# Attention on TensorE with 64-row score matmuls, grouped state and value matmuls, and five tasks per chunk

**Profiler page.** How to read it: one execution, slowest core, us unless ns; L and a number is a source line. 1 busy time by engine, 2 the same in 40 slices (tenths; PEclk the granted TensorE clock), 3 DMA queues, 4 the chain that set the end, 5 groups by cost and what they waited for, 6 DMA issues and landing times.

```text
span 1035.1 us, 16390 instructions
## 1 busy us (share of the span) xinstructions
PE 976.8 (94%) x5682; PEld 930.4 (90%) x5682; DVE 689.9 (67%) x989; ACT 443.1 (43%) x862; POOL 371.6 (36%) x317
## 2 busy tenths in 40 slices
PE   3678889999999999999999999999999999999996
PEld 2457778999989999899999999999999999999996
DVE  7869989989889889799889566333433343333332
ACT  2225545455454454454554675332323333333332
POOL 6635556666567666666656430000000000000000
PEclk9669999999999999999999999999999999999998
DMA  5234322121121321221212442010101010100000
GB/s 178 102 109 128 128 64 75 52 84 54 51 88 61 101 78 53 66 74 51 86 52 66 149 127 79 1 47 1 47 1 46 0 46 0 46 12 34 24 1 26
DMA packets 16941, 64.21 MB, mean 62 GB/s; under 512 B 2144, under 2 KB 2144, under 8 KB 16864
## 3 DMA queue, kind: packets, MB, share of 16 engines
q1 hardware_dynamic: 16864, 63.24, 18.3%
HBM read 51.44 MB, written 9.44 MB: 59 GB/s over the span
## 4 chain that ended last, share of the span: by engine, by line
PE 85%; DVE 7%; issue 4%; POOL 1%; DMA 1%; ACT 1%; DVEq 0%; SPq 0%; ACTq 0%; POOLq 0%
PE acc L897 37%; PE hid L886 36%; PE att L849 4%; PE att L865 3%; PE att L860 3%; PE att L874 2%; DVE decay L660 1%; DVE w_lo L739 1%; DVE g_lo L751 1%; PE att L830 1%; DVE act_c L784 1%; DVE decay L629 1%; DVE state L728 0%; PE att L836 0%; PE att L837 0%
## 5 line engine op out<-in xcount | busy, mean ns | idle before, releaser
L886 PE MATMUL hid<-x_hl,w_hi 128*128 128x384 f32 x1536 | 391.4, 335 | 8.1 <-DMA x_hl<-x_last 5.0
L886 PEld LDWEIGHTS hid<-x_hl,w_hi 128*128 128x128 f32 x1536 | 278.1, 188 | 9.2 <-DMA x_hl<-x_last 5.3
L897 PE MATMUL acc<-g_hi,w_hi 128*128 128x384 f32 x768 | 268.5, 350 | 8.4 <-DVE g_lo L751 5.9
L886 PE MATMUL hid<-x_hl,w_lo 128*128 128x384 f32 x768 | 257.4, 335 | 0.0
L897 PE MATMUL acc<-g_hi,w_lo 128*128 128x384 f32 x768 | 257.1, 335 | 0.0
L897 PE MATMUL acc<-g_lo,w_hi 128*128 128x384 f32 x768 | 256.9, 335 | 0.0
L788 DVE TENSOR_TENSOR act_r<-hid,act_r 128x384 f32<-128x384 f32 x128 | 71.4, 558 | 244.8 <-ACT act_r L576 244.8
L476 POOL TENSOR_TENSOR act_r<-act_r,act_c 128x384 f32<-128x384 f32 x128 | 142.1, 1110 | 151.7 <-ACT act_c L582 150.3
L576 ACT ACTIVATE act_r<-hid 128x384 f32<-128x384 f32 x128 | 63.0, 492 | 259.5 <-PE hid L886 259.5
L751 DVE TENSOR_TENSOR g_lo<-act_r,g_hi 128x384 fp32r<-128x384 f32 x256 | 164.7, 643 | 3.8 <-ACT g_hi L556 3.1
L897 PEld LDWEIGHTS acc<-g_hi,w_hi 128*128 128x128 f32 x768 | 144.2, 188 | 19.0 <-DVE g_lo L751 9.3
(11 more groups left out here) (70 smaller groups left out, 924.5 us busy)
## 6 DMA issues: line engine op xcount, KB each, us to landing
rkw<-in_rkw SPq DMA_DIRECT2D x25, 770.0 KB, 4.9
vv<-in_v SPq DMA_DIRECT2D x26, 512.0 KB, 3.6
stage<-in_weights SPq DMA_DIRECT2D x32, 384.0 KB, 3.1
x_scratch<-acc_out SPq DMA_DIRECT2D x8, 576.0 KB, 3.0
rkw<-x_scratch SPq DMA_DIRECT2D x8, 576.0 KB, 4.0
out<-acc_out SPq DMA_DIRECT2D x8, 576.0 KB, 3.1
x_hl<-x_last SPq DMA_DIRECT2D x16, 144.0 KB, 3.7
rkw<-in_rkw SPq DMA_DIRECT2D x1, 512.0 KB, 3.6
```

The costliest lines, as they stand in the source:

```text
L886: last = nc.tensor.matmul(h_ps[f % 2][:, 0:N], w, x[:, kc, part, :], start=kc == 0 and n == 0, stop=kc == KC - 1 and n == 2)
L897: last = nc.tensor.matmul(acc_ps[m][:, 0:N], w, g[:, f % WR, :], start=f == 0 and n == 0, stop=f == FS - 1 and n == 2)
```

**Timings so far.**

| what | value |
|---|---|
| median of 3 runs | 1035.61 us (1034.04 to 1036.46) |
| span of the profiled execution | 1035.1 us |
| PE busy | 976.8 us (94%) |
| PE weight loads busy | 930.4 us (90%) |
| VectorE busy | 689.9 us (67%) |
| ScalarE busy | 443.1 us (43%) |
| GpSimd busy | 371.6 us (36%) |
| score matmuls, L849 | 192 passes, 54.1 us |
| value matmuls, L865 | 368 passes, 40.7 us |
| state matmuls, L860 | 152 passes, 37.9 us |
| state update matmuls, L874 | 184 passes, 27.2 us |

**Reference program.**

```python
for t in range(S):                                   # attention, per batch and head
    cur = einsum('bhd,bhe->bhde', u[None] * kt, vt)
    y[:, :, t] = einsum('bhd,bhde->bhe', rt, state + cur)
    state = wt[:, :, :, None] * state + einsum('bhd,bhe->bhde', kt, vt)
...
h = x @ w_in                                         # first MLP
g = where(h >= 1, h, where(h <= -1, 0, (h + 1) ** 2 / 4))
x = g @ w_out
...
h = x @ w_in2                                        # second MLP
out = (h / (1 + exp(-1.702 * h))) @ w_out2
```

**Change tried.** The block-diagonal copy of the queries goes, with the ScalarE operations that fill it and its clearing at the start. Scores become one task AA of eight matmuls, one per head, that contract over that head's 64 rows; the two heads of a pair write to two PSUM banks. YY issues all four state matmuls first and then all eight value matmuls. UU becomes eight matmuls of 64 columns, one per head, instead of four of 128 columns. The chunk has five tasks, so that the 15 steps carry one task each, and VectorE's preparations for the next chunk are dealt to other tasks (decays to TK, queries to DG); the masking of both score banks follows AA. The diff's core:

```diff
-TASKS = 6
+TASKS = 5
-TK, DG, AA0, AA1, YY, UU = range(TASKS)
+TK, DG, AA, YY, UU = range(TASKS)
+BANK = {TK: 0, DG: 1, YY: 1, UU: 2}
+AA_BANKS = (2, 0)
-CONSTS = 7
+CONSTS = 6
...
 # GpSimd
-                        nc.gpsimd.memset(r_bd[:, :, :, :], 0.0).then_inc(consts, 1)
...
 # ScalarE
-                    def spread(t, c):
-                        b = t.parity(c)
-                        wait(act, consts, CONSTS)
-                        wait(act, r_dec_done, t.chunk(c + 1))
-                        wait(act, aa_done, t.chunk(c) * 2)
-                        for hh in range(2):
-                            rows = slice(hh * HP, (hh + 1) * HP)
-                            nc.scalar.activation(r_bd[rows, :, hh, :], pairs(r_dec[b][rows, :]), ACT.Copy
-                                                 ).then_inc(r_bd_done, 1)
...
 # VectorE
-                        if t is START and task == TK and c < CPT - 1:
-                            decays(t, c + 1)
-                            queries(t, c + 1)
+                        if task == TK:
+                            if t is not START:
+                                decays(t, c + 1)
+                            elif c < CPT - 1:
+                                decays(t, c + 1)
+                                queries(t, c + 1)
...
                         elif task == DG:
...
                             if t is not START:
-                                decays(t, c + 1)
-                        elif task in (AA0, AA1):
-                            half = task - AA0
-                            wait(dve, aa_done, t.chunk(c) * 2 + half + 1)
+                                queries(t, c + 1)
+                        elif task == AA:
+                            wait(dve, aa_done, t.chunk(c + 1))
                             wait(dve, y_done, t.chunk(c))
-                            nc.vector.tensor_tensor(pairs(a_sb[:, half, :]), pairs(bank[:, :]),
-                                                    before[:, :, :].to_broadcast([P, NJ, C]), ALU.mult).then_inc(a_ready, 1)
-                            if t is not START and half == 0:
-                                queries(t, c + 1)
-                            elif t is not START:
+                            for hh in range(2):
+                                nc.vector.tensor_tensor(pairs(a_sb[:, hh, :]), pairs(x_ps[AA_BANKS[hh]][:, :]),
+                                                        before[:, :, :].to_broadcast([P, NJ, C]), ALU.mult).then_inc(a_ready, 1)
+                            if t is not START:
                                 inverses(t, c + 1, 0)
...
 # TensorE
-                        elif task in (AA0, AA1):
-                            half = task - AA0
-                            wait(pe, r_bd_done, t.chunk(c + 1) * 2)
-                            if half == 0:
-                                wait(pe, state_ready, t.chunk(c) * 2)
-                            else:
-                                wait(pe, k_nat_ready, t.chunk(c + 1))
-                            for jj in range(NJ // 2):
-                                j = half * (NJ // 2) + jj
-                                last = nc.tensor.matmul(bank[:, jj * 2 * C:(jj + 1) * 2 * C], k_dec[b][:, j * C:(j + 1) * C],
-                                                        r_bd[:, j, :, :].rearrange("p h c -> p (h c)"), start=True, stop=True)
+                        elif task == AA:
+                            wait(pe, r_dec_done, t.chunk(c + 1))
+                            wait(pe, state_ready, t.chunk(c) * 2)
+                            wait(pe, k_nat_ready, t.chunk(c + 1))
+                            for j in range(NJ):
+                                cols = slice(j * C, (j + 1) * C)
+                                for hh, rows in enumerate(HEADS):
+                                    last = nc.tensor.matmul(x_ps[AA_BANKS[hh]][:, cols], k_dec[b][rows, cols],
+                                                            r_dec[b][rows, cols], start=True, stop=True)
                             last.then_inc(aa_done, 1)
                         elif task == YY:
...
+                            first = t.restarts(c)
+                            if not first:
+                                for j in range(NJ):
+                                    cols = slice(j * P, (j + 1) * P)
+                                    nc.tensor.matmul(bank[:, cols], state[:, j, :], r_dec[b][:, cols], start=j == 0, stop=False,
+                                                     skip_group_check=True)
                             for j in range(NJ):
                                 cols = slice(j * P, (j + 1) * P)
-                                if not t.restarts(c):
-                                    nc.tensor.matmul(bank[:, cols], state[:, j, :], r_dec[b][:, cols], start=True, stop=False,
-                                                     skip_group_check=True)
-                                for hh in range(2):
+                                for hh, rows in enumerate(HEADS):
                                     h = 2 * j + hh
-                                    a = a_sb[:, h // NJ, (h % NJ) * C:(h % NJ + 1) * C]
-                                    last = nc.tensor.matmul(bank[hh * HP:(hh + 1) * HP, cols],
-                                                            vv[b][:, NT + h * HP:NT + (h + 1) * HP], a,
-                                                            start=t.restarts(c), stop=True, skip_group_check=True)
+                                    last = nc.tensor.matmul(bank[rows, cols], vv[b][:, NT + h * HP:NT + (h + 1) * HP],
+                                                            a_sb[:, hh, cols], start=first and j == 0, stop=True,
+                                                            skip_group_check=True)
                             last.then_inc(y_done, 1)
                         elif task == UU:
-                            wait(pe, a_ready, t.chunk(c) * 2 + 1)
+                            wait(pe, a_ready, t.chunk(c + 1) * 2)
                             for j in range(NJ):
-                                cols = slice(j * P, (j + 1) * P)
-                                last = nc.tensor.matmul(bank[:, cols], k_nat[:, cols],
-                                                        vv[b][:, NT + j * P:NT + (j + 1) * P], start=True, stop=True)
+                                to = slice(j * HP, (j + 1) * HP)
+                                for hh, rows in enumerate(HEADS):
+                                    h = slice((2 * j + hh) * HP, (2 * j + hh + 1) * HP)
+                                    last = nc.tensor.matmul(x_ps[BANK[UU]][rows, to], k_nat[:, h],
+                                                            vv[b][:, NT + h.start:NT + h.stop], start=j == 0, stop=True,
+                                                            skip_group_check=True)
                             last.then_inc(u_done, 1)
```

More of the change, by code:

```diff
@@ L132, in build @@
         r_dec = [sb(f"r_dec{n}", [P, NT]) for n in range(2)]
-        r_bd = sb("r_bd", [P, NJ, 2, C])
         k_dec = [sb(f"k_dec{n}", [P, NT]) for n in range(2)]
@@ L189, in program @@
             rk_lo_done = sem("rk_lo_done")
-            r_bd_done = sem("r_bd_done")
-            done = [sem(f"task{n}_done") for n in (TK, DG, AA0, YY, UU)]
+            done = [sem(f"task{n}_done") for n in range(TASKS)]
             tk_done, dg_done, aa_done, y_done, u_done = done
@@ L414, in keys @@
                         wait(pool, rkw_loaded[b], (t.nth_of_parity(c) + 1) * 16)
-                        wait(pool, aa_done, (t.chunk(c) - 1) * 2)
+                        wait(pool, aa_done, t.chunk(c) - 1)
                         wait(pool, inv_done, t.chunk(c + 1) * 2)
@@ L461, in attend @@
                             check_decays(t, c)
-                        if task == (TK if t is START else AA0):
+                        if task == (TK if t is START else AA):
                             products(t, c + 1)
@@ L530, in attend @@
                             wait(act, u_done, t.chunk(c))
-                            nc.scalar.activation(k_nat[:, :], x_ps[TK % XBANKS][:, :], ACT.Copy).then_inc(k_nat_ready, 1)
-                        elif task == (DG if t is START else AA1) and not (t is START and c == CPT - 1):
+                            nc.scalar.activation(k_nat[:, :], x_ps[BANK[TK]][:, :], ACT.Copy).then_inc(k_nat_ready, 1)
+                        elif task == (DG if t is START else AA) and not (t is START and c == CPT - 1):
                             products_hi(t, c + 1)
                         elif task == YY:
-                            if not (t is START and c == CPT - 1):
-                                spread(t, c + 1)
                             if c == 0:
@@ L596, in _ @@
                         products_hi(START, 0)
-                        spread(START, 0)
                     else:
@@ L645, in queries @@
```

(50 more changed lines are left out.)

**Predicted.** Nearly full TensorE was taken to bound the kernel until VectorE runs out of slack. 1035.6 us less 37 of savings plus 11 given back for waits gave 1010 us, range 998 to 1025.

**Outcome.** Change in run time: +0.97%.

| | before | after |
|---|---|---|
| median | 1034.82 us (1033.95 to 1036.46, 4 runs) | 1043.64 us (1042.03 to 1044.25, 4 runs) |
| span of the profiled execution | 1035.1 us | 1040.5 us |
| TensorE busy | 976.8 us | 951.8 us |
| span less TensorE busy | 58.3 us | 88.7 us |

The ratio of after to before is 1.0097 (95% interval 1.0076 to 1.0118): the change makes the kernel slower by about 9 us, where 1010 us was forecast. In the profiled executions TensorE did get rid of 25.0 us of busy time, but it stands idle for 30.4 us more.

The account below looks back on a forecast made before the run.

Parts of the forecast that it names:

- Matmul savings: Per chunk: output 1.14 us saved in 18 chunks, scores 0.60 in 21 if row halves overlap, state update 0.
- The start: START at half the clock: shorter groups and dropped spreading save about 4 us, less the second masking on the chain.
- The term for new waits: VectorE at about 96% busy, and value matmuls waiting for two back-to-back maskings, give back 11 us of the savings.
- The strongest way to the other side: Row halves not overlapping and costlier narrow updates (10 us), plus stalls over 1 us per chunk: 1041 us; slower 0.08.
- The premise: Where the change acts, TensorE is busy 58.24 of 60 us: removed matmul time shortens the run until VectorE lacks slack.

**Why the prediction was wrong.**

The forecast was 1010 us (998 to 1025), faster; the kernel took 1043.64 us, 0.97% slower than before. The main cause: merging the two score tasks put ScalarE's conversion of the u term (rk_hi) into the same task as GpSimd's two products that it converts. GpSimd needs about 2.9 us for them behind its MLP work, and ScalarE stood about 4.0 us (at most 4.3) in its queue for them in each chunk, 76.2 us in 19 chunks where it had been 23.1 in 20. The hidden activation that TensorE's next matmuls depend on stood behind that wait. With the conversion alone moved one task later the kernel took 1004.97 us, 39 us less than 1043.64, and 2.8% less than the kernel before the change. With GpSimd's following instruction (rk_lo) moved alone it took 1043.74 us.

- **Matmul savings (forecast: 1.14 us per chunk in the output, 0.60 in the scores because matmuls in opposite row halves overlap, 0 in the state update): the mechanism was right, the sizes nearly.** Measured from a group's first pass to the down-projection behind it, the output group fell from 3.15 to 2.22 us (0.93 saved in each of 18 chunks, 16.7 us), the scores from 1.74 to 1.20 (0.54 in each of 21, 11.3 us), and the update from 0.89 to 0.73 (3.4 us in all). Together that is 31.4 us, where 33 were forecast. With the change of tile ahead of the group, 0.10 us each in scores and update, it is about 27 us. In the output 2.01 us were forecast, state and value passes added up. The 0.21 us above that lie between the first state pass and the first value pass: 1.08 us, where the forecast counted 0.87 for eight passes. The change of tile stands there; how much of the 0.21 us is due to it was not separated. The Trainium skill, page "TensorEngine Tiling (Array Packing)", section "Tiling Modes", says that changing the tiling mode drains the engine, while different tiles run in parallel. This case's trace agrees in its times: eight changes of tile in the interleaved group cost 0.93 us more than two, and 16 passes with 64 rows, which would need 1.74 us one by one at 0.11, took 1.20.
- **The start (forecast: 4 us saved): right.** The first hidden matmul begins at 62.3 us where it began at 67.3.
- **The term for new waits (forecast: VectorE's work is unchanged, its load and the two maskings back to back give back 11 us): this is the step that failed.** It looked for a new limit in the busy shares, and checked VectorE alone. The wait that grew was ScalarE's for GpSimd, which the forecast put at nothing: the time in which TensorE was not busy grew by 30.4 us, and 25.1 of these went again when the conversion alone was moved. The whole diff shows it: products at task AA0 and their conversion at AA1 before, both at AA after. In the trace of the kernel before GpSimd takes 2.6 us for the two products (323.93 to 326.53 us), from which the wait could have been estimated. What the forecast did count was too large: with the conversion moved, VectorE's load, the back-to-back maskings and everything else added 5.3 us to the time in which TensorE was not busy (58.3 to 63.6), where 11 were given back.
- **The strongest way to the other side was named wrongly.** It was said to be row halves that do not overlap, with VectorE late: 1041 us. The time came near to that number by chance, on a different route: the row halves overlap, and TensorE's wait for the output's masked scores was only 4.4 us between 100 and 560 us.
- **The balance.** TensorE's busy time fell by 25.0 us, and the rest of the span grew by 30.4 (58.3 to 88.7). With the conversion moved, busy time is 939.1 us and the rest 63.6, in a span of 1002.7; busy time is then 37.7 us below that of the kernel before, where 37 were forecast. Against the kernel after, 25.1 us of the 37.8 us of span come from idle time and 12.7 from busy time. An estimate from the mean granted clocks (0.973 over 1040.5 us, 0.976 over 1002.7) puts about 4 of the 12.7 us down to the lower clock; the kernel after shows 0.94 and 0.97 in two 60 us windows (from 100 and from 280 us) where the kernel before shows 1.00. The rest of the 12.7 us stays open.

The premise that matmul time removed from a nearly full TensorE shortens the run until VectorE is out of slack held only in part. In the kernel before, grouping the output matmuls alone took 20.2 us off TensorE's busy time and 8 us off the total (1026.72 us), with VectorE busy for 387.3 of the 420 us from 100 to 520 us (92%). Why the old order of tasks let only 8 of 20 us through was not taken further. In the kernel after, interleaving the state and value matmuls of the output again put 16.2 us back on; the span stayed as it was (1040.7 against 1040.5 us), and the median rose by 3.2 us to 1046.82.

**What to carry to other kernels.**

When a change merges or deals out pipeline stages anew, list for each engine which instruction hands over to which, in which stage it stood before and in which it stands after: a producer and its consumer on another engine that come into the same stage put the producer's whole time into the consumer's queue, ahead of everything that stands behind it. Busy shares don't show whose wait it is; the sign in this profile was that no engine was busier in the stretch and the time was longer. A consumer whose result isn't needed soon (rk_hi is used in task DG of the next chunk, four tasks later) is better put a stage behind its producer: here that was worth 39 us of 1044.

**What the runs showed of the hardware.**

Two matmul streams with 64 contraction rows each, in opposite row halves and different PSUM banks, overlap as those with 64 output columns do: 1.20 us for 16 fp32 passes of 128 columns against 1.13, where 0.11 us for each would make 1.74. A group of such half tiles starts 0.27 us behind the full-tile pass before it, where another full tile starts 0.17 us behind it.

Idle time can cost twice. With the conversion and the products put in one task of the kernel before, the granted clock between 100 and 520 us fell to 0.89, and the same matmuls took 48.6 us more busy time beside 48.2 us more of idle time. There, 10 us in which TensorE was busy for 4.26 were followed by 10 us at a granted clock of 0.54. In the kernel after the change TensorE is busy for 388 of the 420 us from 100 to 520 us, its waits for g_lo are 2.3 us at most, and the granted clock is 0.99.
